# One written order for sixteen attention slots and eight MoE tiles, in place of a hardware loop

## The diff under test

The hardware loop is gone: `order()` builds one sorted list over all 16 slots and 8 tiles, and every engine emits it as straight code with constant semaphore values.

Slots 0 to 3 are ordered anew. The phases of slot 1 get a buffer of their own in `h1` (`tmp_early`, `chain_early`) and start during the preparation of slot 0; ACT's `a0`, `a1` and DVE's `d0` for slot 2 move into slot 0, the rest of its phases behind `T1` of slot 1; the phases of slot 3 move from the end of slot 1 to between `T1` and `T5` of slot 2, and its `bp` to 10.8. From slot 4 on, the phases are placed by a rule that gives 22 of the slot before, or somewhat later where the last rotation stands later.

Further: `rk` and `rq` are on DVE up to slot 6; ACT instead of POOL builds the masks; PE issues 8 idle products where it issued 12 (4 for 6); on SP the loads of slot 2's decays, slot 1's k and q and slot 0's v go ahead of the five larger weights. In the MoE, the first fill of the second stage waits for `x2T` group by group, and the first fill of the last stage waits for the three groups that each of its two parts reads.

```diff
-N_DVE, N_DVE_PHASE, N_TURN, N_CHAIN = (12, 11), 10, 38, 23
+N_DVE = (12, 11)
 N_LEVELS, N_MK = 7, 6
-AHEAD = ("a0", "d0", "d1", "a1", "d2", "d3", "unit", "a2", "d4", "d5")
+TOTAL = B * SLOTS
+MOE_FILLS = [list(range(0, 25)), list(range(25, FILLS))]
+LAST_SCANNED_BY_DVE, LAST_ROTATED_BY_DVE = 2, 6
...
+def order(lag=0.0):
+    for p in range(EARLY):
+        put(p, early_attention(-40.0 * (EARLY - p)))
+        put(p, [(-40.0 * (EARLY - p) + at, a) for at, a in
+                ((0.1, "d1"), (0.2, "d2"), (0.3, "d3"), (0.4, "unit"), (2.5, "a2"), (2.6, "d4"), (2.7, "d5"))])
+    put(1, [(-54.0, "a0"), (-47.0, "d0"), (-46.9, "a1")])
...
+        if p == EARLY:
+            put(p, [(1.5, "a0"), (1.55, "d0"), (1.6, "d1"), (1.7, "a1"), (2.7, "d2"), (2.8, "d3"), (2.9, "unit"), (3.4, "a2"),
+                    (3.5, "d4"), (3.6, "d5")])
+            local = 10.8
+        elif p + 1 < TOTAL:
+            first = max(turned + 2.2, start - sum(parts(f) for f in MOE_FILLS[(p + 1) % QUADS]) + 22.0)
+            put(p, phases(first))
+            local = max(first + 10.6, start + 4.6)
+        if p + 1 < TOTAL:
+            on_dve = p + 1 <= LAST_ROTATED_BY_DVE
+            put(p, [(max(local - 5.5, start + shift + 6.2), "d6"), *factors(local, on_dve)])
+            turned = local + (14.0 if on_dve else 16.2)
...
-    att += [(5.2, "d6"), (17.75, "bp"), (18.55, "norm")]
+    steps += [(5.2, "d6"), (20.9, "bp"), (21.7, "norm"), *((22.5 + 1.9 * i, ("scan", 2 ** i)) for i in range(6))]
...
+            load_a(0, 2)
+            load_kq(0, 1)
+            load_v(0, 0)
             for dst, src in ((wo_sb, wo), (w3_sb[0], w1), (w3_sb[1], w2), (w3_sb[2], w3),
                              (wo2_sb, wo2)):
                 sp.dma_start(dst[:], src.rearrange("(c x) f -> x c f", x=P)).then_inc(ld_w, 16)
-            for p in range(EARLY):
-                load_v(0, p)
-                load_kq(0, p + 1)
-                if p + 2 <= EARLY:
-                    load_a(0, p + 2)
+            load_v(0, 1)
+            load_kq(0, EARLY)
...
-                    if g == 0 and i == 0:
-                        pe.wait_ge(x2_done, per_tile(b, t, KM, KM))
                     for c in range(KM):
+                        if g == 0 and i == 0:
+                            pe.wait_ge(x2_done, per_tile(b, t, KM, c + 1))
...
-                    if n == 0 and part == 0:
-                        pe.wait_ge(h2_done, per_tile(b, t, K2, K2))
+                    if n == 0:
+                        pe.wait_ge(h2_done, per_tile(b, t, K2, todo[-1] + 1))
...
-                        idle_work(12 if step_n < STEPS - 1 else 6)
+                        idle_work(8 if step_n < STEPS - 1 else 4)
...
+            loaded = False
+            for kind, p, a in order():
+                if kind == "att":
+                    step(0, p, a)
+                    continue
+                if not loaded:
+                    pe.wait_ge(ld_w, 16 * (2 * 4 * HQ + 5))
+                    loaded = True
+                moe_fill(0, p, *a)
...
-            for p in range(EARLY):
-                for place, a in early_slot(p):
-                    step(0, place, a)
-            pe.wait_ge(ld_w, 16 * (2 * 4 * HQ + 5))
-            with pe.Fori(0, B - 1) as b:
-                for p in range(EARLY, EARLY + SLOTS):
-                    slot(b, p, MOE_FILLS[p % QUADS])
-            for p in range(EARLY, SLOTS):
-                slot(B - 1, p, MOE_FILLS[p % QUADS])
-            for f in range(FILLS):
-                for i in range(parts(f)):
...
+            def build_masks():
...
+            for place, a in ((-1, "a0"), (-1, "a1"), (0, "a0"), (-1, "a2")):
+                step(0, place, a)
+            act.wait_ge(consts, 1)
+            build_masks()
+            for place, a in ((-1, "bp"), (-1, "pre"), (0, "a1")):
+                step(0, place, a)
...
+            for p in range(1, TOTAL):
+                local_products(p)
+                if p > LAST_SCANNED_BY_DVE:
+                    scans(p)
+                if p > LAST_ROTATED_BY_DVE:
+                    turns(p)
```

More of the change, by code:

```diff
@@ L135, in early_slot @@
[L135 to L143, removed]
-    att += [(5.2, "d6"), (17.75, "bp"), (18.55, "norm")]
[L145 to L150, removed]
+    steps += [(at[i - 1] + (0.35 if i > 6 else -0.4) * scale, ("L", i)) for i in range(2, STEPS + 1)]
@@ new lines, in score_steps, with early_attention @@
+    steps += [(at[i - 1] + 0.3 * scale, ("Q", i)) for i in range(1, STEPS + 1)]
+    steps += [(at[i] + 0.9 * scale, ("D", i)) for i in range(STEPS)]
+    steps += [(at[i] - 0.05 * scale, ("B", i)) for i in range(1, 7)]
+    steps += [(at[5] + scale, "X")]
+    return steps
+def early_attention(start):
+    steps = [(0.5 + 1.2 * i, ("T", i)) for i in range(TURNS)]
+    steps += [(4.0, "M"), (4.1, "W"), (6.9, ("B", 0)), *score_steps(9.5, 3.4, 5.1, 3.4)]
+    steps += [(37.2, ("K", 0)), (37.3, ("K", 1)), (37.4, ("K", 2)), (38.5, "U"), (39.5, ("Y", 0)), (39.6, ("Y", 1))]
+    steps += [(5.2, "d6"), (20.9, "bp"), (21.7, "norm"), *((22.5 + 1.9 * i, ("scan", 2 ** i)) for i in range(6))]
+    steps += [(36.0, "pre"), (37.3, "c0"), (37.31, "c1"), (37.32, "c2"), (38.6, "rk"), (38.7, "rq")]
+    return [(start + at, a) for at, a in steps]
@@ new lines, in attention, with phases @@
+def attention():
+    steps = [(0.2, ("T", 0)), (0.6, ("T", 1)), (1.4, ("T", 2)), (2.2, ("T", 3)), (3.0, ("T", 4)), (3.8, ("T", 5))]
+    steps += [(2.6, "M"), (2.65, "W"), (5.0, ("B", 0)), *score_steps(5.5, 1.9, 3.0)]
+    return steps + [(21.2, ("K", 0)), (21.5, ("K", 1)), (21.9, ("K", 2)), (23.2, "U"), (24.9, ("Y", 0)), (25.5, ("Y", 1))]
+def phases(first):
+    steps = ((0.0, "a0"), (0.6, "d0"), (0.65, "d1"), (1.0, "a1"), (2.1, "d2"), (2.2, "d3"), (2.3, "unit"), (3.1, "a2"),
+             (3.5, "d4"), (4.3, "d5"))
+    return [(first + at, a) for at, a in steps]
@@ new lines, in factors, with put @@
+def factors(local, on_dve):
+    steps = [(local, "bp"), (local + 8.8, "pre"), (local + 9.2, "c0"), (local + 10.8, "c1"), (local + 12.4, "c2")]
+    return steps + ([(local + 12.45, "rk"), (local + 12.5, "rq")] if on_dve else [])
+def order(lag=0.0):
+    steps = []
+    def put(p, items):
+        steps.extend((at, ("att", p, a)) for at, a in items)
+    for p in range(EARLY):
[3 more added lines that the diff above has]
+    put(1, [(-54.0, "a0"), (-47.0, "d0"), (-46.9, "a1")])
+    start, turned = 0.0, 0.0
+    for p in range(EARLY, TOTAL):
+        shift = 2.0 if p == EARLY + 1 else 0.0
+        put(p, [(start + shift + at, a) for at, a in attention()])
+        if p == EARLY:
[10 more added lines that the diff above has]
+            turned = local + (14.0 if on_dve else 16.2)
+        start += sum(parts(f) for f in MOE_FILLS[p % QUADS])
+    start = 0.0
+    for p in range(EARLY, TOTAL + QUADS):
+        for f in MOE_FILLS[p % QUADS]:
+            for i in range(parts(f)):
+                late = min(lag, 0.3) if F_O2 - 2 <= f < F_O2 or f == F_W - 1 else lag
+                steps.append((start + 0.5 + (late if i == parts(f) - 1 else 0), ("moe", p // QUADS - 1, (f, i))))
+                start += 1.0
+    return [x for _, x in sorted(steps, key=lambda x: x[0])]
@@ L294, in last_y @@
         def last_y(eng, b, p):
[L296 removed]
+            if p == 0:
                 return
@@ L631, in step @@
                     last.then_inc(tr_filled[tr_at(p, f)], 1)
-            def slot(b, p, moe):
-                for kind, a in plan(moe):
-                    if kind == "moe":
-                        moe_fill(b, p // QUADS - 1, *a)
-                    elif has(b, p, a):
-                        step(b, p + (a in AHEAD), a)
             pe.wait_ge(eye, 1)
@@ L1077, in step @@
                     assert count[0] == N_DVE[unit_of(p)], count[0]
-            def slot(b, p, moe):
-                for kind, a in plan(moe, LAG):
-                    if kind == "moe":
-                        moe_fill(b, p // QUADS - 1, *a)
-                    elif has(b, p, a):
-                        step(b, p + (a in AHEAD), a)
             for s in mo_drained:
```

329 lines of the change are left out of this document (148 added, 181 removed).

## The computation

```python
for t in range(768):                       # B=4, H=8, D=48: complex decaying state per head
    S_re, S_im = ar*S_re - ai*S_im + k[t] v[t]^T, ar*S_im + ai*S_re   # a scaled to |a| <= 0.999
    y[t] = q[t] @ S_re
x = y.transpose(0, 2, 1, 3).reshape(3072, 384)
x = (silu(x @ w_gate) * (x @ w_val)) @ w_out          # d_ff 1536
x = maximum(x @ w1, x @ w2, x @ w3) @ w_out2           # d_ff 768
```

## Baseline

| | |
|---|---|
| median of three runs | 1391.1 us (1389.62 to 1393.15) |
| the profiled execution | 1392.18 us |
| its span (first to last instruction) | 1390.4 us |
| mean granted PE clock | 0.977 of full speed |
| PE busy | 1254.2 us (90%), 12128 matmuls |
| DVE, ACT, POOL busy | 836.4, 547.8, 544.8 us |
| HBM read and written | 37.75 MB, 7.08 MB |

### Profiler output for the unedited kernel

One profiled execution on the slowest core, in us unless ns is written; L12 is line 12 of the kernel. 1 busy time (PEld: TensorE's weight loads), 2 busy tenths in 40 slices (PEclk: granted clock), 3 DMA queues, 4 the chain that ended last, 5 costly groups with the idle time before them and its releaser, 6 DMA issues.

```text
span 1390.4 us, 30742 instructions
## 1 busy us (share of the span) xinstructions
PE 1254.2 (90%) x12128; PEld 793.7 (57%) x12128; DVE 836.4 (60%) x1221; ACT 547.8 (39%) x1136; POOL 544.8 (39%) x720
## 2 busy tenths in 40 slices
PE   0477689999999989999999989999999999999998
PEld 0366556665565556665565556665565556665555
DVE  7788767673958557673958547673858556341101
ACT  2534444545363344545353344534353343421100
POOL 3404082733646443733645443643645443000000
PEclk9996789999999999999999999999999999999999
DMA  3940101010010201010010201010010100000000
GB/s 84 238 139 19 42 12 41 13 36 27 2 43 3 64 8 40 14 36 26 2 43 3 59 13 40 15 36 26 2 43 3 49 13 1 10 2 18 0 0 17
DMA packets 55549, 44.59 MB, mean 32 GB/s; under 512 B 39904, under 2 KB 45280, under 8 KB 55392
## 3 DMA queue, kind: packets, MB, share of 16 engines
q1 hardware_dynamic: 51936, 37.76, 10.8%
q10 hardware_dynamic: 3456, 4.72, 0.9%
HBM read 37.75 MB, written 7.08 MB: 32 GB/s over the span
## 4 chain that ended last, share of the span: by engine, by line
PE 62%; POOL 14%; issue 10%; DVE 8%; ACT 3%; POOLq 1%; DMA 1%; DVEq 0%; SPq 0%; ACTq 0%
PE mo L493 17%; PE mo L479 16%; PE mo L486 14%; POOL chain_tmp L350 4%; POOL bp_tmp L374 3%; PE mo L500 3%; POOL un L351 3%; PE sc L571 2%; PE mo L508 2%; POOL bp L378 2%; PE sc L577 2%; POOL bp L377 2%; PE sc L600 1%; PE tr L590 1%; PE tr L537 1%
## 5 line engine op out<-in xcount | busy, mean ns | idle before, releaser
L493 PE MATMUL mo<-x2T,w_sb 128*128 128x384 f32 x864 | 298.2, 494 | 4.7 <-ACT x2T L675 4.7
L493 PEld LDWEIGHTS mo<-x2T,w_sb 128*128 128x128 f32 x864 | 157.8, 190 | 106.8 <-ACT x2T L675 7.1
L479 PE MATMUL mo<-xT,wv_sb 128*128 128x384 f32 x576 | 209.9, 501 | 0.0
L479 PE MATMUL mo<-xT,wg_sb 128*128 128x384 f32 x576 | 203.7, 490 | 0.0
L486 PE MATMUL mo<-h,wo_sb 128*128 128x384 f32 x576 | 198.5, 490 | 0.0
L479 PEld LDWEIGHTS mo<-xT,wg_sb 128*128 128x128 f32 x576 | 108.2, 192 | 69.9 <-issue 1.8
L486 PEld LDWEIGHTS mo<-h,wo_sb 128*128 128x128 f32 x576 | 105.0, 190 | 63.5 <-issue 1.4
L903 DVE TENSOR_TENSOR QT<-QT,MB 96x768 f32<-96x768 f32 x96 | 113.6, 1183 | 43.4 <-PE sc L571 25.2
L479 PEld LDWEIGHTS mo<-xT,wv_sb 128*128 128x128 f32 x576 | 103.4, 191 | 57.3 <-issue 1.2
L893 DVE TENSOR_TENSOR KT<-KT,MB 96x768 f32<-96x768 f32 x96 | 130.5, 1360 | 4.6 <-DVE h L862 4.5
L775 ACT COPY MK<-KT 96x768 f32<-96x768 f32 x80 | 73.7, 921 | 134.2 <-DVE KT L893 131.6
(11 more groups left out here) (133 smaller groups left out, 1844.4 us busy)
## 6 DMA issues: line engine op xcount, KB each, us to landing
kn<-in_k_dram SPq DMA_DIRECT2D x16, 288.0 KB, 4.5
qn<-in_q_dram SPq DMA_DIRECT2D x16, 288.0 KB, 4.5
out_dram<-x2T ACTq DMA_DIRECT2D x24, 192.0 KB, 1.9
un<-in_a_re_dram SPq DMA_DIRECT2D x15, 288.0 KB, 3.2
un<-in_a_im_dram SPq DMA_DIRECT2D x15, 288.0 KB, 3.3
w_sb<-in_moe_w_dram SPq DMA_DIRECT2D x3, 1152.0 KB, 15.9
v_turned<-in_v_dram SPq DMA_DIRECT2D x8, 288.0 KB
wo_sb<-in_moe_w_out_dram SPq DMA_DIRECT2D x1, 2304.0 KB, 21.2
```

What stands on the lines that cost most here:

```text
L479: last = nc.tensor.matmul(mo[bank][:, 0:TOK], w[:, c, g * P:(g + 1) * P], xT[:, c, :], start=c == 0, stop=c == KM - 1)
L493: last = nc.tensor.matmul(mo[bank][:, 0:TOK], w3_sb[i][:, c, g * P:(g + 1) * P], x2T[:, c, :], start=c == 0, stop=c == KM - 1)
```

## On the chip

The kernel now needs 2.2% less time.

The changed kernel takes 1360.3 us (median of four runs, 1359.7 to 1362.1) against 1391.8: ratio 0.9776, 95% interval 0.9761 to 0.9792. The profiled execution took 1359.9, its span 1358.1. Forecast were 1351 and a range of 1341 to 1371.

A forecast was written before the change was run, and what follows sets the result against it. Until 202 us a chain through ACT, DVE and POOL sets the time, then PE is the bound; 13 + 11.8 + 4.7 + 5.1 + 5.5 = 40.1 off 1392.2 gives 1352.1, as median 1351. Range 1341 to 1371.

The forecast's parts named there:

- Start of slot 0: In slot 0, rotation of q to `S0`: ACT's first copies start 6.7 us sooner; gain 5.0 after deductions.
- Score steps: Slots 0 and 1: fewer idle products save 0.6 and 0.4, slot 2's `d0` and `a1` cost 1.7; net -0.7.
- Slot 0 to 1 and 1 to 2: From rotation to next `S0`: first copy 2.0 us after rotation, gain 3.6; then ACT's chain of 25.2, gain 5.5.
- Early part: Before slot 2's third score step at 202 us: terms sum to 13.4, taken as 13, bounds 3 and 20.
- rival 3: New order of slots 2 to 4 costs the start's gain; slots 3 and 4 each wait 5 us: 1362, chance 0.09.
- MoE waits and the clock: First fills of MoE's last and second stages gain 11.8 and 4.7; low clock at three tile ends goes, 5.1.
- rival 2: Waits only move, at tile ends to the second half or next transposes: 1362 to 1368, chance 0.12.
- The loop: At two jumps, ACT's 3.62 us issue gap and PE's wait for it go; gain 5.5, bounds 0 and 7.
- Rotations: Slots 3 to 6, moved from POOL to DVE, 2.8 us each on DVE: price 0, bounds -2 and +3.
- Rival 1: Clock stays low in slots 0 and 1 with fewer idle products, 10 us in all: 1361, chance 0.12.
- Rival 4: Straight code pays for reaching new code, 4.6 us a gap, once in each of 14 slots: 1416, chance 0.04.

## Afterwards

### Why the prediction was in its range, and where it missed

- *Start of slot 0*, 5.0: 4.9. Right.
- *Score steps*, -0.7 for slots 0 and 1: wrong by size. Slot 0 takes 41.8 us from `S0` to `Y` instead of 37.9, slot 1 39.4 instead of 37.6, 5.7 in sum. Up to the last score step the term was right: from `S0` to `S7` slot 0 takes 30.0 us instead of 28.5 (`d0` is 1.5) and slot 1 27.5 instead of 28.1. The step that failed is that the clock behind `S7` stays as it was: there PE runs at the lower level now, and from `S7` to `Y` both slots take 11.8 and 11.9 us instead of 9.5, 4.8 in sum. A second step failed and cost little: POOL's products do not end before their new place on PE, they end at 69.0 in slot 0, and PE waits 2.56 there and 1.20 in slot 1. With these waits moved away the two slots are only 1.4 us shorter in sum.
- *Slot 0 to 1 and 1 to 2*, 3.6 and 5.5: from `Y` of slot 0 (97.15 before, 96.10 now) to `S0` of slot 1, 20.9 us became 17.4, so 3.5. From `Y` of slot 1 (155.65 and 152.91) to `S0` of slot 2, 34.6 became 26.6, so 8.0: from the rotation to `S0` ACT's chain takes 23.5 us (156.0 to 179.5), where 25.2 were added up. These terms were not too high.
- *Early part*, 13: the first fill of the MoE is 12.5 sooner. But the forecast took that as won for good. Of 12.1 us under the same waits, 4.4 are left at the end; 4.8 go in slots 2 and 3, to ACT's phases between the copies, a wait of 2.38 at the first transposes of slot 3 and a fill at the low clock, and 2.1 in slots 4 and 5. That is rival 3, at 7 of its 10 us. It came beside the gain at the first fill, which the forecast had right.
- *MoE waits and the clock*, 21.6: of 17.4 us of waits 16.8 went, where 16.5 were priced, and no last stage is at the low clock. The step that failed is that nothing stood behind them: the scans on POOL, 20 us long, had been just in time (0.14 us to spare), and PE now comes for them sooner. And 5.1 for the clock and 4.9 of the wait for `h2` had gone with the new order already, so that in it the new waits could not win them. Measured worth: 16.7 in the order of before, 10.1 in the new order, 14.0 with the scans moved out of the way. That is rival 2, but with a place it didn't name: it looked at the second half of the stage and the next transposes, not at POOL. Rival 3 had written that there was "no slack" at the scans, and no term of the sum used it.
- *The loop*, 5.5: 11.8. The jumps' waits were seen, the 0.7 us of every tile between them were not, nor that one of the three clock drops goes with it; why that one does is open.
- *Rotations*, 0: wrong. In the new order the constant is worth 13.5 us, with the shift of the phases that hangs on it; bounds of -2 and +3 came from DVE's mean busy time, which says nothing of when a result is due.
- *Rival 1* (low clock): half of it came, 4.8 us of its 10, behind `S7` in both slots and not in the score steps before it. That its time, 1361, is nearly the measured one is luck, as the other terms moved too, and the 1.3 us that twelve idle products give back in the two slots are gone in slot 2. For it the prediction read the clock line a slice too early: 0.6 to 0.8 stand in slices 4 to 6, from 104 us on. The Trainium skill (TensorE: Matmul & The Clock Gate, What's actually happening) has activity as what releases the higher clock. The traces agree: with the longer idle work the granted clock is 0.84 instead of 0.76 between 60 and 113 us.
- *Rival 4* (straight code runs dry): no idle time of 3 us on issue at ACT. The Trainium skill (Runtime: NRT & Kernel Launch, Instruction fetch mechanics) says that an engine has to wait for the fetch of a taken branch's target where that is not yet at hand. The two tiles with a jump agree: they lose 3.6 and 3.3 us when the loop is written out.

The total along the runs: 1392.7, written out 1380.9 (-11.8), with the new order 1370.4 (-10.5), with the new waits 1360.3 (-10.1). The forecast had 5.5, 13 and 21.6: 6.3 too little and 14.0 too much, so part of its nearness is luck. Taken in the other sequence the parts are others: written out 1380.9 (-11.8), with the new waits 1364.9 (-16.0), with the new order 1360.3 (-4.6). The order and the waits win partly the same microseconds, and a sum of separate terms counts these twice.

### What to carry to other kernels

Where an engine is near full and a wait on it is taken away, the other producers have that much less time: before adding up the waits, list for each producer how long before its use it ends. Waits of 0.2 to 0.6 us, as at the scans here, mean that it is next. Then try to move the use of the late result, which here took a few constants and gave 13 us, more than the new waits had in the changed kernel. A constant can move more than its name says; look at what the rule makes of it before giving the difference a cause. And read the slots at the start one by one: a lead at the first fill is won only when it is still there two tiles later.

### What the runs showed of the hardware

- A loop on four engines cost 0.7 us for each of the tiles inside it without a jump (154.8 against 154.1), beside the 3.6 and 3.3 us of those with one.
- The granted clock fell behind waits of 2.26 and 2.32 us, and it held behind one of 2.26 and one of 2.63. What tells them apart was not found.
- The waits for `h2` and `x2T` cost PE busy time beside their own length: with them a tile's matmuls take 0.4 to 0.5 us more (148.71 against 148.28, and 148.57 against 148.10). The waits for the scans did not: with them gone PE's busy time from 202 us on is the same (1124.1 and 1124.5).
- In the first slots the granted clock and the durations disagree: in the kernel before it reads 0.99 from 59.2 to 97.2 us, but 24 idle products take 5.49 us at 63.6 and 2.94 at 73.3.
